# MoE tile loop: each optional pair of tiles followed in the program by its own last products, and constants for the first tile's weight pieces

### What is the reference?

```python
attn_out = _attn_ref(**attn_kwargs)                      # B, H, S, D = 4, 8, 576, 64
x = attn_out.transpose(0, 2, 1, 3).reshape(B, S, H * D)  # 4 x 576 x 512
x = _moe_ref(x=x, **moe_kwargs)                          # token mix, then 512 -> 2048 -> 512
return _moe2_ref(x=x, **moe2_kwargs)

def _moe2_ref(x, w_gate, w_local, w1, w2):               # E, F = 8, 1024
    logits = np.einsum('bsd,de->bse', x, w_gate)
    local_gate = 1.0 / (1.0 + np.exp(-np.einsum('bsd,de->bse', x, w_local).squeeze(-1)))
    for b in range(B):
        prev_e = -1
        for s in range(S):
            fresh_e = int(np.argmax(logits[b, s]))
            if s == 0 or local_gate[b, s] < 0.5:
                e = fresh_e
            else:
                e = prev_e if prev_e >= 0 else fresh_e
            prev_e = e
            p = softmax(logits[b, s])
            h = np.maximum(x[b, s] @ w1[e], 0.0)
            out[b, s] = p[e] * (h @ w2[e])
```

### What does the change do?

On PE each optional pair is followed, in the order of the program, by an `If` that holds the last `down`, with the next pair in its `Else`. The registers of a tile's weights are loaded one tile earlier, ahead of the transposes of the hidden values. ACT and DVE take the expert (1) and the place (`2 * W`) of the first tile's pieces from constants, with no register loads and no `If`; ACT waits there for `table_ready` in place of `tables`, and reads `last_tile` in tile 1.

```diff
@@ -1437,23 +1437,43 @@
         last_weights = [None]
 
         def tile(t, j):
-            if j and t > 1:
-                last_weights[0] = weights_of(t - 1)
-            weights = weights_of(t) if t > 1 else second_weights[0] if t else (0, 0)
+            weights = next_weights[0]
             up(t, j, *weights)
             turn_x(t + 1, 1 - j)
             if t:
                 down(t - 1, 1 - j, *last_weights[0])
             last_weights[0] = weights
+            if t == 0:
+                next_weights[0] = second_weights[0]
+            elif t + 1 < TILES:
+                next_weights[0] = weights_of(t + 1)
             turn_hidden(t)
-            if t == 3:
-                pe.wait_ge(tables, 1)
-                end_of[0] = pe.value_load(last_tile[0:1, 0:1], min_val=LEAST, max_val=TILES - 1)
-                end_of[1] = weights_of(end_of[0])
-
-        end_of = [None, None]
-        tiles_in_pairs(pe, tile, lambda: end_of[0])
-        down(end_of[0], 0, *end_of[1])
+
+        def last_or_more(t):
+            if t + 1 >= TILES:
+                down(t, 0, *last_weights[0])
+                return
+            with pe.If(end < t + 1):
+                down(t, 0, *last_weights[0])
+            with pe.Else():
+                tile(t + 1, 1)
+                tile(t + 2, 0)
+                last_or_more(t + 2)
+
+        next_weights = [(0, 0)]
+        for t in range(4):
+            tile(t, t % 2)
+        pe.wait_ge(tables, 1)
+        end = pe.value_load(last_tile[0:1, 0:1], min_val=LEAST, max_val=TILES - 1)
+        for t in range(4, LEAST + 1):
+            tile(t, t % 2)
+        at_least = last_weights[0]
+        with pe.If(end > LEAST):
+            tile(LEAST + 1, 1)
+            tile(LEAST + 2, 0)
+            last_or_more(LEAST + 2)
+        with pe.Else():
+            down(LEAST, 0, *at_least)
 
     def scalar(act):
         act.wait_ge(keep_turned, 1)
@@ -1475,15 +1495,20 @@
             nc.scalar.activation(x_upper[:].rearrange("p c n -> p (c n)"), p_x[:], ACT.Copy).then_inc(x_upper_done, 1)
 
         x_part(0)
-        act.wait_ge(tables, 1)
+        act.wait_ge(table_ready, 1)
 
         def tile(t, j):
-            nxt = act.value_load(split_of[0:1, bass.ds(t, 1)], min_val=0, max_val=E - 1)
-            at_w = 2 * W - act.value_load(weights_at[0:1, bass.ds(t, 1)], min_val=0, max_val=2 * W)
-            with act.If(nxt > 0):
-                if t:
+            if t == 0:
+                upper_pieces(1, range(KC), 2 * W)
+            else:
+                if t == 1:
+                    act.wait_ge(tables, 1)
+                    end_of.append(last_of(act))
+                nxt = act.value_load(split_of[0:1, bass.ds(t, 1)], min_val=0, max_val=E - 1)
+                at_w = 2 * W - act.value_load(weights_at[0:1, bass.ds(t, 1)], min_val=0, max_val=2 * W)
+                with act.If(nxt > 0):
                     act.wait_ge(up_done, t)
-                upper_pieces(nxt, range(KC), at_w)
+                    upper_pieces(nxt, range(KC), at_w)
             act.wait_ge(up_done, t + 1)
             act.wait_ge(hid_turned, 2 * t + 2)
             nc.scalar.activation(hid[:], p_up[:], ACT.Relu).then_inc(relu_done, 1)
@@ -1494,12 +1519,15 @@
                 act.wait_ge(hid_turned, 2 * t + 3 + half)
                 of = slice(half * 512, half * 512 + 512)
                 nc.scalar.activation(hid_upper[:].rearrange("p f n -> p (f n)")[:, of], p_turn[:, of], ACT.Copy).then_inc(hid_upper_done, 1)
-            with act.If(nxt > 0):
-                act.wait_ge(down_done, t + 1)
-                upper_pieces(nxt, range(KC, PIECES), at_w)
-
-        end = last_of(act)
-        tiles_in_pairs(act, tile, lambda: end)
+            if t == 0:
+                upper_pieces(1, range(KC, PIECES), 2 * W)
+            else:
+                with act.If(nxt > 0):
+                    act.wait_ge(down_done, t + 1)
+                    upper_pieces(nxt, range(KC, PIECES), at_w)
+
+        end_of = []
+        tiles_in_pairs(act, tile, lambda: end_of[0])
 
     def vector(dve):
         steps = [0]
@@ -1631,10 +1659,13 @@
 
         def tile(t, j):
 
-            nxt = dve.value_load(split_of[0:1, bass.ds(t, 1)], min_val=0, max_val=E - 1)
-            at_w = 2 * W - dve.value_load(weights_at[0:1, bass.ds(t, 1)], min_val=0, max_val=2 * W)
-            with dve.If(nxt > 0):
-                lower_pieces(nxt, range(KC), at_w)
+            if t == 0:
+                lower_pieces(1, range(KC), 2 * W)
+            else:
+                nxt = dve.value_load(split_of[0:1, bass.ds(t, 1)], min_val=0, max_val=E - 1)
+                at_w = 2 * W - dve.value_load(weights_at[0:1, bass.ds(t, 1)], min_val=0, max_val=2 * W)
+                with dve.If(nxt > 0):
+                    lower_pieces(nxt, range(KC), at_w)
             x_part(t + 1)
             if t:
                 output(t - 1, 1 - j)
@@ -1642,8 +1673,11 @@
                 dve.wait_ge(hid_upper_done, 2 * t + 1 + half)
                 of = slice(half * 512, half * 512 + 512)
                 v.tensor_tensor(hid_lower[:].rearrange("p f n -> p (f n)")[:, of], p_turn[:, of], hid_upper[:].rearrange("p f n -> p (f n)")[:, of].bitcast(F32), ALU.subtract).then_inc(hid_split, 1)
-            with dve.If(nxt > 0):
-                lower_pieces(nxt, range(KC, PIECES), at_w)
+            if t == 0:
+                lower_pieces(1, range(KC, PIECES), 2 * W)
+            else:
+                with dve.If(nxt > 0):
+                    lower_pieces(nxt, range(KC, PIECES), at_w)
 
         def output(t, j):
             dve.wait_ge(down_done, t + 2)
```

### What did one profiled run look like?

How to read it: one execution, slowest core, us unless ns; L and a number is a source line. 1 busy time by engine, 2 the same in 40 slices (tenths; PEclk the granted TensorE clock), 3 DMA queues, 4 the chain that set the end, 5 groups by cost and what they waited for, 6 DMA issues and landing times.

```text
span 1105.1 us, 20107 instructions
## 1 busy us (share of the span) xinstructions
PE 1053.1 (95%) x7142; PEld 923.2 (84%) x7143; DVE 514.0 (47%) x1022; ACT 469.6 (42%) x914; POOL 371.2 (34%) x341
## 2 busy tenths in 40 slices
PE   6999899999989999998999999999988999999996
PEld 5665799999779999977998997999977788888885
DVE  4675554445454444544444452322275534245641
ACT  5675543444454443455434343322114433244530
POOL 4454322623502462451146224079411112111121
PEclk9999999999999999999999999999999999999998
DMA  7887151525352452525143213232065533154611
GB/s 160 189 183 187 39 125 55 140 88 130 102 120 55 123 140 84 134 78 143 23 135 103 86 47 115 101 134 77 1 218 188 164 127 128 50 197 161 212 34 41
DMA packets 110730, 127.54 MB, mean 115 GB/s; under 512 B 67229, under 2 KB 67229, under 8 KB 110624
## 3 DMA queue, kind: packets, MB, share of 16 engines
q1 hardware_dynamic: 104480, 114.54, 36.5%
q0 software_dynamic: 3600, 11.01, 3.1%
q10 hardware_dynamic: 2544, 0.59, 0.2%
HBM read 88.16 MB, written 10.22 MB: 89 GB/s over the span
## 4 chain that ended last, share of the span: by engine, by line
PE 82%; SPq 6%; ACT 3%; DVE 3%; issue 3%; DMA 2%; POOL 0%; ACTq 0%; DVEq 0%; POOLq 0%
PE mlp_banks L697 19%; PE mlp_banks L689 18%; PE p_down L1387 11%; PE p_up L1387 10%; PE aux L647 6%; PE score_banks L623 5%; PE score_banks L630 5%; PE p_turn L1414 2%; DMA mlp_rows<-z_rows 1%; PE aux L590 1%; PE p_x L1381 1%; SPq L291 1%; PE mlp_banks L672 1%; DVE stat L939 1%; PE mlp_banks L679 1%
## 5 line engine op out<-in xcount | busy, mean ns | idle before, releaser
L794 ACT ACTIVATE ex<-score_banks,stat 128x576 f32<-128x576 f32 x132 | 97.7, 740 | 178.1 <-DVE stat L939 178.0
L469 POOL CAST w_hi<-stage 128x1024 fp32r<-128x1024 f32 x64 | 66.5, 1039 | 288.2 <-PE mlp_banks L689 240.2
L697 PE MATMUL mlp_banks<-hid_hi,w_hi 128*128 128x320 f32 (+1 forms) x512 | 158.7, 310 | 0.8 <-DVE hid_lo L987 0.8
L689 PE MATMUL mlp_banks<-u_hi,w_hi 128*128 128x320 f32 (+1 forms) x512 | 157.2, 307 | 2.1 <-ACT u_hi L843 1.7
L948 DVE SCALAR_TENSOR_TENSOR ex<-score_banks,stat,ex 128x576 f32<-128x576 f32 x132 | 107.7, 816 | 107.4 <-ACT stat L798 105.6
L474 POOL TENSOR_TENSOR w_lo<-stage,w_hi 128x1024 fp32r<-128x1024 f32 (+1 forms) x70 | 154.0, 2201 | 4.8
L697 PE MATMUL mlp_banks<-hid_lo,w_hi 128*128 128x320 f32 (+1 forms) x512 | 151.5, 296 | 0.0
L697 PE MATMUL mlp_banks<-hid_hi,w_lo 128*128 128x320 f32 (+1 forms) x512 | 151.5, 296 | 0.0
L689 PE MATMUL mlp_banks<-u_hi,w_lo 128*128 128x320 f32 (+1 forms) x512 | 151.5, 296 | 0.0
L689 PE MATMUL mlp_banks<-u_lo,w_hi 128*128 128x320 f32 (+1 forms) x512 | 151.4, 296 | 0.0
L987 DVE SCALAR_TENSOR_TENSOR hid_lo<-mlp_banks,hid_hi 128x256 fp32r<-128x256 f32 (+1 forms) x128 | 58.4, 456 | 113.1 <-ACT hid_hi L845 112.5
(11 more groups left out here) (238 smaller groups left out, 1819.1 us busy)
## 6 DMA issues: line engine op xcount, KB each, us to landing
stage<-in_moe_w_ch SPq DMA_DIRECT2D x64, 512.0 KB, 3.7
w_raw<-in_moe_w SPq DMA_DIRECT2D x64, 512.0 KB, 5.1
q_tiles<-q_parts SPq DMA_DIRECT2D x30, 320.0 KB, 3.9
q_tiles<-q_parts SPq DMA_DIRECT2D x60, 160.0 KB, 4.1
k_tiles<-k_parts SPq DMA_DIRECT2D x60, 144.0 KB, 3.4
raw_q<-in_q SPq DMA_DIRECT2D x32, 128.0 KB, 3.1
raw_v<-in_v SPq DMA_DIRECT2D x32, 128.0 KB, 3.0
raw_k<-in_k SPq DMA_DIRECT2D x28, 128.0 KB, 2.7
```

Source lines behind the costliest of these rows:

```text
L469: nc.gpsimd.tensor_copy(w_hi[:, n % RING], stage[:, n % 2]).then_inc(w_upper, 1)
L689: last = nc.tensor.matmul(bank[:, 0:w], ch1(a, g, d, c), of[:, d, cols], start=(d == 0 and n == 0), stop=(d == KC - 1 and n == 2))
L697: last = nc.tensor.matmul(bank[:, 0:w], ch2(a, g, q, c), of[:, q, 0:w], start=(q == 0 and n == 0), stop=(q == QUARTER - 1 and n == 2))
L794: nc.scalar.activation(ex_of(n), score_of(n), ACT.Exp, bias=stat[:, n % 4, 0:1], scale=-1.0).then_inc(exp_done, 1)
```

### What were the times without the change?

| what | value |
|---|---|
| median of 3 runs (lowest to highest) | 1110.26 us (1107.96 to 1113.25) |
| profiled execution, its span | 1106.8 us, 1105.1 us |
| PE busy | 1053.1 us (95%) |
| DVE busy | 514.0 us (47%) |
| ACT busy | 469.6 us (42%) |
| POOL busy | 371.2 us (34%) |
| granted clock of PE, mean | 0.995 |

### What happened to the run time?

Faster: a run takes 0.75% less time than it did.

| what | before | after |
|---|---|---|
| median of the runs timed together | 1110.26 us (5 runs, 1107.41 to 1113.25) | 1100.34 us (5 runs, 1098.34 to 1102.60) |
| ratio, 95% interval | | 0.9925 (0.9907 to 0.9944) |
| profiled execution, its span | 1106.8 us, 1105.1 us | 1100.43 us, 1098.7 us |
| PE busy | 1053.1 us | 1050.1 us |
| DVE, ACT, POOL busy | 514.0, 469.6, 371.2 us | 513.9, 469.9, 370.6 us |

What follows compares the result with a forecast made beforehand. PE, working almost without a gap, was taken to bound the expert stage; gains of 2.2 to 2.4 us (start), 0.4 (middle) and 1.8 (end) made about 4.6 us, so 1105.6 us, between 1102 and 1109.5.

Steps and rivals of the forecast that it cites:

- The end: PE's last second product: the 1.8 us gap at the jump over pairs not run goes; 1.8 us, perhaps 2.0.
- The start: Expert stage's start: constants start ACT's weight pieces some 3.3 us sooner, shrinking PE's waits for `hid` and `x_upper`; 2.2 to 2.4 us.
- The middle: PE's one 0.5 us gap, registers read ahead of a first product: fewer loads needed there, 0.4 us.
- The rival: Register loads ahead of every tile's transposes open half-microsecond gaps in some 19 tiles: 9.5 us, about 1115 us; no own chance.

### Why was the prediction wrong?

The forecast was 1105.6 us, within 1102 to 1109.5, from a gain of 4.6 us. Measured were 1100.34 us, below the range, and 8.3 us gained by the ratio (6.2 to 10.3). The traces put 7.08 us of it in the expert stage.

**The main cause.** PE's jump over the pairs that aren't run cost 3.7 us within the last product, twice what its gap showed. The 24 products took 9.52 us before and 5.86 us after. Of the difference, 1.84 us is the gap. Some 1.56 us is that the products behind it ran at a granted clock of 0.50 for over 3 us, so that 21 of them took 6.71 us. The last 0.26 us is the second start of the products behind a pause: where a wait without a jump cut the same 24 into 4 and 20 at a clock of 1.00, they took 6.12 us (1.20 + 4.92) in place of 5.86. With the layout alone, every register load and the other engines left as they were, the product took 5.86 us and the kernel was 3.4 us faster (ratio 0.9969). With only the first tile's pieces on ACT and DVE taken from constants, and PE's program as before, the jump was still there, and the product took 9.82 us (0.97 + 2.13 + 6.72).

**The end: the place right, the size wrong.** The forecast counted the gap, 1.8 us, perhaps 2.0; the stretch from the last transposes to the last copy of the output gave 3.92. The step that failed is the pricing of the jump by the idle time that the waits show, with nothing for the products behind it. The missing 2.1 us are the clock (1.56), the second start (0.26), and 0.26 us by which the first product of the last `down` no longer starts late (1.54 us behind the start of the transposes in place of 1.80).

That idle time is enough to bring the clock down, with no jump, is shown in two ways. With PE made to idle for 2.96 us in its last product, the 20 products behind took 6.46 us at a clock of 0.50 for some 3 us; with transposes put into the same wait they took 4.65 us at 1.00. And in the stages ahead of the experts, where PE waits four times for 1.68 to 1.85 us without a jump, the clock fell behind such a wait in 12 of 32 cases in the eight traces. It doesn't fall each time: with 1.66 us of idle time in the last product it stayed at 1.00. In the three traces that have the jump it fell each time. Whether the jump adds to what the idle time does isn't shown; the slow products cost no more behind it (1.56 us) than behind the wait of 2.96 us (6.46 less 4.92 us, 1.54). The page before gives only a hint: its row of granted clock ends in an 8 behind a row of nines, but that slice also holds 3.3 us at 0.50 behind the last of PE's work, and stretches of one microsecond are needed to see the fall within the product.

The Trainium skill's page "TensorE: Matmul & The Clock Gate" (Part 1: The HAM clock gate) says that an idle array falls back to 1.2 GHz and is given 2.4 GHz again once it has been busy. These runs agree (0.50 behind 2.96 us of idle time, 1.00 with the wait filled). The Trainium skill's page "Runtime: NRT & Kernel Launch" (Instruction fetch mechanics) says that a taken branch whose target isn't among the instructions held forces a fetch before the engine can go on. The traces agree that the jump stalls PE, for 1.84, 2.13 and 2.18 us in three of them, and that the stall is gone where the program runs straight on. The forecast gave that fetch as the reason of the gap; no view here shows the fetch of PE's instructions itself.

**The start: right.** Forecast were 2.2 to 2.4 us, from weight pieces that begin 3.3 us sooner on ACT; the first product of the second tile started 2.34 us sooner in the traces, counted from that of the first, and one gap of 0.68 us was left where two of 1.79 and 0.97 us had been. With the constants alone the kernel was 3.1 us faster (ratio 0.9972, 1.8 to 4.4 us). Which part of the 3.3 us was the wait for the tables and which the register loads wasn't tried apart.

**The middle: too small.** The one gap of 0.5 us, where PE reads the number of tiles, was to give 0.4 us. It went entirely (0.51 us), the first product behind it took 0.24 us less, and all that lies between the two ends gave 0.82.

**The rival was not there.** The register loads that now stand ahead of every tile's transposes opened no gap: PE's waits in the stage after are 0.7 and 0.5 us, none of them "issue".

**What stays open.** The ratio gives 8.3 us and the stage of the two traces 7.08; the interval holds both. But 7.08 us off the median of 1110.26 is 1103.2 us, inside the forecast's range, so what the traces explain doesn't by itself account for 1100.34. The profiled execution of the kernel before was itself a short one (1106.8 us, where the timed ones took 1107.41 to 1113.25). The clock is a likely part of the rest. At the stage's start, in two other executions that had both gaps there (1.8 and 1.0 us), it fell behind them, and the first product of the second tile took 7.19 and 7.18 us, against 5.86 in the profile before. In none of the five profiled kernels with only the 0.68 us gap did it fall there. It also fell for over 3 us in one to four places ahead of the expert stage, which began between 826.8 and 830.2 us in the eight traces; the two that are compared had one such place each. How often it falls in the kernel before isn't known, so this share is argued, not shown.

### What carries over to other kernels?

Where a program's length is known only on the chip, lay out the likely path so that it runs straight into what ends it, and put what is skipped behind: a jump on the engine that bounds the kernel can cost more than its gap (3.7 us here, with a gap of 1.84). Price an idle time of TensorE with the products behind it as well, by the granted clock in narrow stretches and by the time of a product there against its usual time. One trace doesn't tell what a gap does to the clock: look at the same gap in several executions. Where a gap can't be avoided, independent work in it can keep the clock up, but only if the engine really has that work during the gap.

### What did the runs show of the hardware?

- Work queued ahead of PE's jump hid none of it: with 40 transposes (4.37 us) in front, the gap was still 2.18 us and began only when they had ended. Why isn't known; whether PE reaches the jump only then wasn't tried.
- The same idle time in the same place brings the granted clock down in some executions and not in others. Behind waits of 1.68 to 1.85 us without a jump it fell in 12 of 32 cases. The two gaps of 1.8 and 1.0 us around eight transposes brought it down in two traces of three. In the last product it fell behind 2.96 us and behind the jump's gaps of 1.84, 2.13 and 2.18 us (the first two with 0.77 and 0.97 us of idle time just ahead of their three products), and stayed up behind 0.51 and 1.66 us around four products.
- Where the clock fell in the last product, it cost nearly the same each time: 1.5 us (6.46 against 4.92 us for 20 products), 1.6 us (7.41 against 5.86 us for 24) and 1.6 us in the kernel before (7.68 against 6.12 us for 24 cut in two by a pause).
- A pause in a product costs about 0.26 us beyond its own length, with the clock at 1.00 throughout (6.12 against 5.86 us for 24 products).
